# Seven half-width products for w_out in every other chunk pair of stage 1

## The edit

In stage 1 the chunk pairs 0, 2, 4 and 6 of a tile now use a seven-product scheme, with both squares of the pair on ScalarE; pairs 1, 3, 5 and 7 keep full-width products, written into the same eight half-width accumulators. These take all of y_psum, so the second buffer of stage 1 is gone: ScalarE copies eight products to SBUF (m_out1), and GpSimd combines them (combine1). The sum of squares for the norm goes to bank[0], and the up product of chunk 12 waits until the root has read it. TensorE runs two pairs ahead. right_hi, right_lo and x_raw have one buffer where they had two; the tile of 384 tokens comes first in stage 1 and is done without the scheme; w_out arrives by quadrants, whose sums are made once. Stage 2 uses the same seven-product form with sums built one from another (four sums on each side), and w_out2 is split at the end of stage 1.

```diff
 LAG1, LAG2 = 3, 2
+LAG_PAIRS = 2
...
+        right_hi = sbuf("right_hi", [P, SPLIT, HALF_TILE], F32R)
+        right_lo = sbuf("right_lo", [P, SPLIT, HALF_TILE], F32R)
+        right_sum = sbuf("right_sum", [P, 4, HALF_TILE])
+        right_raw = sbuf("right_raw", [P, 5, HALF_TILE])
...
@@ ScalarE, stage 1 @@
+            def m_out1(t):
                 act.wait_ge(hidden_used, F1 * (t + 1))
-                if not known(t, 1):
-                    act.wait_ge(x_stored, 16 * t)
-                act.activation(y[:, :, 0:w], y_psum[:, buf, :, 0:w], ACT.Copy).then_inc(y_copied, 1)
+                act.wait_ge(x_normalised, DC * t)
+                act.activation(m_copy[:, 0:X, :], m_psum[:, :, :], ACT.Copy).then_inc(y_copied, 1)
...
+            def seven_pair(t, p):
...
+                    relu(t, 2 * p + k)
+                act.wait_ge(act_done, s + 2)
...
+                for k in range(2):
+                    raw = right_raw[:, B11:B12 + 1, :] if k == 0 else right_raw[:, B21:B22 + 1:B22 - B21, :]
+                    act.activation(raw, halves(act_out[:, k, :]), ACT.Square).then_inc(pair_squared, 1)
+                act.wait_ge(pair_squared, 2 * (n + 1))
+                raw_high(s, 4)
+                sums_high(s, n, 4)
+
+            def whole_pair(t, p):
...
+                for k in range(2):
+                    f = 2 * p + k
+                    act.wait_ge(pair_squared, 2 * n + k + 1)
+                    relu(t, f)
+                    if p == 5 and k == 1:
+                        root(t - 1, bank[0])
...
+                    square_high(t, f, (f // 4 * 2 + k) % SLOTS)
+
+            def tile1(t, buf):
+                for p in range(PAIRS1):
+                    if p == 4:
+                        ss_high(t - 1)
+                    if p % 2 == 0:
+                        seven_pair(t, p)
+                    else:
+                        whole_pair(t, p)
+                    if p == 1 and known(t, 2):
+                        y_out1()
+                    elif p == 1:
+                        m_out1(t - 1)
+                    if p == 2:
+                        y_square(t - 1)
+                    if p == 3:
+                        x_high(TILE, t + 1, 1 - buf)
...
@@ VectorE, stage 1 @@
             def tile1(t):
+                for p in range(PAIRS1):
+                    s, n = F1 * t + 2 * p, seven1(t, p)
+                    if p % 2 == 0:
+                        dve.wait_ge(hidden_lo_done, s)
+                        dve.wait_ge(pair_squared, 2 * (n + 1))
+                        first_sums(n)
+                        second_sum(n)
+                        raw_low(n)
+                        third_sum(n)
+                    else:
+                        square1(t, 2 * p)
+                        sums_low(s - 2)
+                        square1(t, 2 * p + 1)
+                        for f in (2 * p, 2 * p + 1):
+                            whole_low(t, f, (f // 4 * 2 + f % 2) % SLOTS)
+                    if p in (5, 7):
+                        reciprocal_half(t - 1, p // 2 - 2)
...
@@ GpSimd, stage 1 @@
             def tile1(t, buf):
+                if not known(t, 2):
+                    combine1(t - 1)
                 rms_sums(t - 1)
+                x_low(TILE, t + 1, 1 - buf)
...
                 normalise(t - 1)
...
@@ TensorE @@
             def up1(t, f, buf):
...
+                if f == 12 and not known(t, 1):
+                    pe.wait_ge(rms_ready, 2 * t)
...
+            def seven_products(a11, a12, a22, sums, s, n, first, last, ends_all):
...
+                pe.wait_ge(raw_lo_done, n + 1)
+                add(P1, a11, b11, opens=True)
+                add(P2, a12, b21, opens=True)
+                add(P3, sums[S4], b22).then_inc(hidden_used, 1)
+                pe.wait_ge(hidden_lo_done, s + 2)
+                add(P5, sums[S1], t1, opens=True)
+                add(P7, sums[S3], t3)
+                add(P6, sums[S2], t2)
+                add(P4, a22, t4, opens=True).then_inc(hidden_used, 1)
...
+            def tile1(t, buf, last=False):
+                for p in range(PAIRS1):
+                    ahead = p + LAG_PAIRS
+                    for f in range(2 * ahead, 2 * ahead + 2):
+                        if f < F1:
+                            up1(t, f, buf)
+                        elif not last:
+                            up1(t + 1, f - F1, 1 - buf)
+                    if last and ahead >= PAIRS1:
+                        up2(0, ahead - PAIRS1, 0)
+                    if p == 3:
+                        pe.wait_ge(act_done, F1 * t + 2 * p + 3)
+                        square_sum(t - 1, bank[0])
+                    products1(t, p)
...
```

More of the change, by code:

```diff
@@ L81, in columns, with width1, columns1 @@
         return dram[:, :, bass.ds(t * TILE, width(t))]
+    def width1(t):
+        return LAST_WIDTH if isinstance(t, int) and t == 0 else TILE
+    def columns1(dram, t):
+        first = TOKENS - LAST_WIDTH if isinstance(t, int) and t == 0 else (t - 1) * TILE
+        return dram[:, :, bass.ds(first, width1(t))]
     with ExitStack() as ctx:
@@ L109, in build @@
+            left_lo2 = sbuf("left_lo2", [P, PAIRS2, 4, P], F32R, late)
+        wo1_hi = sbuf("wo1_hi", [P, 4, PAIRS1, P], F32R)
+        wo1_lo = sbuf("wo1_lo", [P, 4, PAIRS1, P], F32R)
+        with ExitStack() as early:
+            win_hi = sbuf("win_hi", [P, DC, FF1], F32R, early)
+            win_lo = sbuf("win_lo", [P, DC, FF1], F32R, early)
+        left_hi1 = sbuf("left_hi1", [P, SEVENS1, 4, P], F32R)
+        left_lo1 = sbuf("left_lo1", [P, SEVENS1, 4, P], F32R)
         with ExitStack() as late:
-            right_hi = sbuf("right_hi", [P, 2, len(SPLIT), HALF_TILE], F32R, late)
@@ new lines, in build @@
+            rinv = sbuf("rinv", [P, TILE], F32, late)
+            ss_split = sbuf("ss_split", [P, TILE], F32R, late)
+        sbuf("under_m_copy", [P, 9, HALF_TILE])
+        y = sbuf("y", [P, DC, TILE])
+        piece_raw = sbuf("piece_raw", [P, PIECES_AT_ONCE, PIECE])
+        with ExitStack() as early:
+            qk_raw = sbuf("qk_raw", [P, QK_SLOTS, 2, GROUP, D], F32, early)
+        with ExitStack() as early:
+            left_sum1 = sbuf("left_sum1", [P, SEVENS1, 4, P], F32, early)
+        wg_hi = sbuf("wg_hi", [P, DC, FF2], F32R)
@@ L225, in build, with whole_count, hidden_count, seven1 @@
         W1_PARTS = CUTS * DC
-        PIECE_TILES = len(pieces) // PIECES_AT_ONCE
+        PIECES1 = sum(1 for piece in pieces if piece[3] is not None)
+        PIECE_TILES = PIECES1 // PIECES_AT_ONCE
         UNROLLED = (PIECE_TILES + 2) // 2
+        COMBINED1 = TILES - 1
         m_psum = y_psum[:, :, :, :].rearrange("p a c (h n) -> p (a c h) n", h=2)
         y_quarters = y[:, :, :].rearrange("p c (h n) -> p (c h) n", h=2)
-        left_parts = [slice(L5, L2 + 1), slice(L1, L1 + 1), slice(L6, L6 + 1), slice(L7, L7 + 1)]
+        def whole_count(t, f):
+            return f if known(t, 1) else F1 + PAIRS1 * (t - 1) + f // 4 * 2 + f % 2
+        def hidden_count(t, f):
+            return F1 + PAIRS1 * (TILES - 1) + F2 * t + f
+        def seven1(t, p):
+            return SEVENS1 * (t - 1) + p // 2
+        def seven2(t, p):
+            return SEVENS1 * (TILES - 1) + PAIRS2 * (t - 1) + p
+        def halves(tile):
+            return tile.rearrange("p (h n) -> p h n", h=2)
+        def wo1_cut(tile, n, shift):
+            half, quadrant = divmod(n, 4)
+            pairs = slice(half * PAIRS1 // 2, (half + 1) * PAIRS1 // 2)
+            return tile[:, (quadrant + shift) % 4, pairs, :].rearrange("p n d -> p (n d)")
         def known(n, below):
@@ L250, in load_group, with load_x @@
                     sp.dma_start(qk_raw[:, slot, 1, 0:n, :], k_blocks[:, at, :]).then_inc(qk_loaded[slot], 16)
[L252 to L256, removed]
+            def load_x(source, n):
+                if not known(n, 1):
+                    sp.wait_ge(x_lo_done, DC * n)
+                w = source.shape[-1]
+                sp.dma_start(x_raw[:, :, 0:w], source).then_inc(x_loaded, 16)
             def load_pieces(first):
@@ L376, in normalise @@
             def normalise(t):
-                w = width(t)
+                w = width1(t)
                 r, m, u = rinv[:, 0:w], minus_half_mean[:, 0:w], rms[:, 0:w]
@@ L399, in split_piece, with left_sums1 @@
                 pool.tensor_tensor(lo, raw, f32(hi), ALU.subtract).then_inc(piece_lo_done, 1)
+            def left_sums1():
+                quadrant = [wo1_quadrants[:, :, q, 0:PAIRS1 // 2:2, :] for q in range(4)]
+                total = [left_sum1[:, :, n, :].rearrange("p (h n) d -> p h n d", h=2) for n in range(4)]
+                for half in range(2):
+                    pool.wait_ge(wo1_loaded[half], 16)
+                pool.tensor_tensor(total[S1], quadrant[A21], quadrant[A22], ALU.add).then_inc(left1_summed, 1)
+                pool.tensor_tensor(total[S3], quadrant[A11], quadrant[A21], ALU.subtract).then_inc(left1_summed, 1)
+                pool.wait_ge(left1_summed, 1)
```

(193 more changed lines are left out.)

560 lines of the change are left out of this document (279 added, 281 removed).

## The computation

```python
qn = q / (norm(q, axis=1) + 1e-6); kn = k / (norm(k, axis=1) + 1e-6)
a = softmax(kn.transpose(0, 2, 1) @ qn / tau)            # 256 x 256
x = v @ a                                                 # 6016 x 256
h = np.maximum(x @ w_in, 0.0)                             # stage 1, w_in 256 x 2048
x = h * h @ w_out                                         # w_out 2048 x 256
rms = np.sqrt(np.mean(x * x, axis=-1, keepdims=True) + 1e-6)
xn = x / rms * rms_g                                      # stage 2, d_ff 1536
g = xn @ w_gate
out = g / (1 + np.exp(-g)) * (xn @ w_val) @ w_out2
```

## Baseline

| what | us |
|---|---|
| median of 3 runs (1145.26 to 1145.42) | 1145.4 |
| profiled execution, its own time | 1145.22 |
| its span | 1143.4 |
| PE, PEld busy | 1138.0, 980.6 |
| DVE, ACT, POOL busy | 716.9, 587.9, 300.2 |
| in 152 to 586 us (stage 1): PE busy | 434.0 of 434.0 |
| the same stretch: ACT, DVE, POOL busy | 250.3, 252.9, 171.1 |
| in 630 to 1068 us (stage 2): PE busy | 438.0 of 438.0 |
| the same stretch: ACT, DVE, POOL busy | 190.9, 295.2, 75.8 |

### Its profile

The page is one execution under the profiler, slowest core; times in us unless marked ns, Lnnn a source line. Parts: engine busy times, 40 slices in busy tenths (PEclk is TensorE's granted clock), DMA queues, the critical chain, the costliest instruction groups (busy, mean ns, idle before and its releaser), DMA issues.

```text
span 1143.4 us, 15653 instructions
## 1 busy us (share of the span) xinstructions
PE 1138.0 (100%) x5706; PEld 980.6 (86%) x5706; DVE 716.9 (63%) x959; ACT 587.9 (51%) x858; POOL 300.2 (26%) x239
## 2 busy tenths in 40 slices
PE   9999999999999999999999999999999999999999
PEld 8788888888888888888988888888888888888898
DVE  6875666656556555556655766767666676766663
ACT  6765565555565654655644444434444444444443
POOL 0000563553342243243332121112211112111120
PEclk9999999999999999999999999999999999999999
DMA  9610022021011011011020201101011010100000
GB/s 365 253 59 1 1 79 79 1 79 38 1 37 38 1 37 37 0 33 36 3 92 1 69 1 37 38 1 37 0 37 37 0 37 0 37 32 0 19 1 33
DMA packets 21265, 48.10 MB, mean 42 GB/s; under 512 B 1888, under 2 KB 3936, under 8 KB 20832
## 3 DMA queue, kind: packets, MB, share of 16 engines
q1 hardware_dynamic: 20640, 46.93, 11.5%
q10 hardware_dynamic: 576, 0.52, 0.1%
HBM read 35.13 MB, written 12.32 MB: 41 GB/s over the span
## 4 chain that ended last, share of the span: by engine, by line
PE 99%; DVE 0%; ACT 0%; issue 0%; POOL 0%; ACTq 0%; POOLq 0%
PE bank L875 19%; PE bank L876 19%; PE bank L877 19%; PE y_psum L877 8%; PE y_psum L876 8%; PE y_psum L875 8%; PE y_psum L1033 4%; PE y_psum L1032 4%; PE y_psum L1031 4%; PE bank L882 3%; PE bank L887 0%; PE y_psum L1001 0%; DVE q_rnorm L711 0%; ACT y L602 0%; ACT expd L483 0%
## 5 line engine op out<-in xcount | busy, mean ns | idle before, releaser
L744 DVE SCALAR_TENSOR_TENSOR bank<-bank,act_out 128x512 f32<-128x512 f32 (+1 forms) x192 | 131.3, 684 | 198.5 <-ACT act_out L509 198.5
L509 ACT ACTIVATE act_out<-bank 128x512 f32<-128x512 f32 (+1 forms) x192 | 112.7, 587 | 172.0 <-PE bank L877 167.2
L875 PE MATMUL y_psum<-hidden_hi,wo_hi 128*128 128x512 f32 (+1 forms) x432 | 165.1, 382 | 0.0
L877 PE MATMUL y_psum<-hidden_hi,wo_lo 128*128 128x512 f32 (+1 forms) x432 | 165.1, 382 | 0.0
L876 PE MATMUL y_psum<-hidden_lo,wo_hi 128*128 128x512 f32 (+1 forms) x432 | 165.0, 382 | 0.0
L829 DVE TENSOR_TENSOR right_raw<-bank,act_out 128x512 f32<-128x512 f32 x120 | 82.8, 691 | 105.9 <-PE bank L877 92.7
L876 PE MATMUL bank<-x_lo,w_hi 128*128 128x512 f32 (+1 forms) x384 | 147.6, 385 | 0.0
L877 PE MATMUL bank<-x_hi,w_lo 128*128 128x512 f32 (+1 forms) x384 | 147.6, 384 | 0.0
L875 PE MATMUL bank<-x_hi,w_hi 128*128 128x512 f32 (+1 forms) x384 | 147.6, 384 | 0.0
L360 POOL TENSOR_TENSOR x_lo<-x_raw,x_hi 128x512 fp32r<-128x512 f32 (+1 forms) x48 | 65.7, 1388 | 300.8 <-ACT x_hi L479 300.8
L748 DVE TENSOR_TENSOR hidden_lo<-bank,hidden_hi 128x512 fp32r<-128x512 f32 (+1 forms) x192 | 130.6, 680 | 7.9 <-DVE bank L744 0.4
(11 more groups left out here) (136 smaller groups left out, 2193.0 us busy)
## 6 DMA issues: line engine op xcount, KB each, us to landing
x_raw<-vT SPq DMA_DIRECT2D x11, 512.0 KB, 4.3
normalised_x<-y SPq DMA_DIRECT2D x11, 512.0 KB, 3.0
x_raw<-normalised_x SPq DMA_DIRECT2D x11, 512.0 KB, 4.1
outT<-y SPq DMA_DIRECT2D x11, 512.0 KB, 3.0
qk_raw<-q SPq DMA_DIRECT2D x9, 512.0 KB, 8.7
qk_raw<-k SPq DMA_DIRECT2D x9, 512.0 KB, 10.0
win_raw<-w_in SPq DMA_DIRECT2D x4, 512.0 KB, 11.0
qk_raw<-w_out SPq DMA_DIRECT2D x2, 1024.0 KB, 12.4
```

Source lines behind the costliest of these rows:

```text
L509: act.activation(act_out[:, f % 2, 0:w], bank[f % BANKS][:, 0:w], ACT.Relu).then_inc(act_done, 1)
L744: dve.scalar_tensor_tensor(out=pre, in0=pre, scalar=0.0, in1=act_out[:, f % 2, 0:w], op0=ALU.max, op1=ALU.mult).then_inc(hidden_done, 1)
L875: pe.matmul(out, left[0], right[0], start=start, stop=False)
L877: return pe.matmul(out, left[1], right[0], start=False, stop=stop)
```

## Timing with the edit

The kernel now needs 11.0% more time.

The kernel after takes 1268.66 us (median of 6 runs, 1268.22 to 1277.5) against 1145.33: a ratio of 1.110, 95% interval 1.108 to 1.112. It is slower by 123 us. The three lines of the page that answer to the table of before are these; the third is the granted TensorE clock in 40 slices, in tenths.

The account below looks back on a forecast made before the run. TensorE bounded stage 1 before; after the change, the loop of copy, root and normalising was to set a period near 45.2 us against 43.7. Ten full tiles cost 15 us more, tile 1 about nothing: 1160 us, range 1137 to 1176.

Parts of the forecast that it names:

- the price of the pair's chain: Stage 1, pair 2 on ScalarE: two squares, the sums with the raw split between them and the last conversion take 4.9 us.
- the root's wait: Stage 1, chunk 12: TensorE wants the root's bank at 21.6 us, the root ends at 23.4, a stall of 1.8 us.
- The sign: Whole kernel: slower after the change, with a chance of 0.70, against 0.25 for faster and 0.05 for the same.
- the copy at the start of a tile: Stage 1, ScalarE's copy of eight products: it takes 2.0 us and may start at 0.3 us of its tile.
- the clock: Stage 1, TensorE's stall for the root: counted as 1.8 us, with no lower clock behind it.
- The loop through the normalising: Stage 1: root, pairs 6 and 7, second reciprocal, then normalising to 45.5 us before the next copy; period near 45.2 us.
- The seven products: Stage 1: 0.21 us saved in each of 44 pairs, 9 us in all; a tile's TensorE work falls from 43.7 to 42.9.
- The way to the other side: Stage 1: ScalarE's pair chain some 2 us a tile shorter, both loops hidden, 9 us gained, 1136 us; faster had chance 0.25.

## Looking back

### Why the prediction was wrong in size, and right in its sign

- **The main cause.** The change is slower because it gives VectorE sums and splits whose inputs both lie in SBUF, and in stage 1 GpSimd reads SBUF beside them. The chain of four operations takes 4.9 us beside GpSimd's combining and 2.4 us beside an idle GpSimd, in the same tile. ScalarE waits for that chain in its queue in every seven-product pair, longest in the three of four that have GpSimd beside them, and so copies the accumulators and takes the root of the norm late; TensorE waits for both, 2.8 and 4.2 us a tile, and runs part of the next microseconds at half clock. A tile takes 54.6 us where it took 43.7. With GpSimd's combining, x_lo and normalising cut to 8 columns, and nothing else changed, the kernel took 1201.3 us instead of 1268.7 and a tile 45.0.
- **The step that failed: the price of the pair's chain.** The prediction gave the squares, the sums with the raw split between them and the last conversion of pair 2 4.9 us, with the sums at 774 ns for 512 columns, the mean of an operation of stage 2 (L832). There GpSimd was busy for 75.8 of 438.0 us; in stage 1 it was busy for 171.1 of 434.0 before the change, and the change adds the combining to it. The chain took 7.3 us. With GpSimd's work cut to 8 columns it took 4.7 and the root's wait was 1.7 us (predicted 1.8): these two terms were right for a GpSimd that is not in the way. The sign lay in the trace of before. VectorE's operations of stage 1 (L744 and L748) did not show it, because they read a PSUM bank and one SBUF tile (0.69 us in the middle of the normalising). But L832, whose mean was used, took 0.69 us beside an idle GpSimd and 1.20 beside a busy one; the mean of 774 ns hid both.
- **A wait that was not in the sum: the copy at the start of a tile.** The prediction took it to start 0.3 us after the last product. It started 3.5 us after it: ScalarE was still behind with pair 0, whose sums collide with the normalising, and TensorE stood 2.8 us. With normalising alone cut to 8 columns this wait was gone and the period fell from 54.6 to 51.1 us.
- **A term that was left out: the clock.** A wait of TensorE was priced at its length. The granted clock was 0.63 and 0.69 in the windows with and behind the root's wait, and the two waits of a tile cost 4.6 us beyond their 7.0, most of it by the clock: twelve up products behind the root's wait took 5.29 us where twelve take 2.72. Behind a wait of 1.7 us, with GpSimd's work cut to 8 columns, the clock stayed at 1.00. The page "TensorE: Matmul & The Clock Gate" of the Trainium skill, section "What's actually happening", says that TensorE is throttled by default and that activity releases it; the falls behind the long waits and the unbroken 1.00 in tiles without a wait agree.
- **The loop through the normalising** was predicted to set the period, at 45.2 us. It does not in the kernel after: the normalising ends at 427.7 us and the copy starts at 430.05, held by ScalarE's own queue. With the root's wait taken away it does: copies then wait 1.2 us for it, at a period of 48.7 us. That the tile with GpSimd's work cut to 8 columns took 45.0 us, close to the 45.2, is luck: its normalising was cut too, and its excess over the matmuls is the root's wait. What the loop takes with GpSimd's work whole and no collision, no run shows.
- **What held.** The sign held, though through the waits for the root and the copy and not through the loop. The seven products save about what was said (0.8 us a tile): with both waits out of the way a tile takes 43.0 us against 43.7, and stage 2 keeps its 47.9 us a tile, apart from one wait of 7.3 us where it starts. The way to the other side that was named, ScalarE's chain being 2 us shorter, was not what happened; beside GpSimd, pair 2 alone was 2.4 us longer than the sum had it.

### What to carry to other kernels

Before moving work to VectorE, count the operations that will have both inputs in SBUF and look at what GpSimd does in the same microseconds: a mean taken from a stage where GpSimd is mostly idle is no price for one where it is busy. Look at the shortest and the longest row of the group before using its mean. An engine that is 52% busy can still be late, when its queue holds a wait for another engine ahead of the one instruction that the bottleneck needs; add up that queue from one such instruction to the next, with the collisions in it. And when a change makes a TensorE that never stood wait for some microseconds in every tile, price the wait with the lower clock behind it.

### What the runs showed of the hardware that was not expected

- VectorE operations with two SBUF inputs went from 0.42 to 1.51 us (256 columns) and from 0.95 to 1.49 us (768 columns) beside GpSimd, while one with a PSUM input kept its 0.69 us in the middle of GpSimd's normalising (kernel before); GpSimd's own rows went up as well, 2.55 to 3.33 us for the two halves of L427.
- One wait of TensorE of 1.7 us in a tile left the granted clock at 1.00; waits of 2.8, 3.7 and 4.2 us were followed by windows of 0.63 to 0.92.
